# Order of the input loads and placing of the expert-weight prefetch in a fused attention and soft-MoE kernel

## The diff under test

SyncE's loop over the attention steps is rewritten. q and k of step i+2 are asked for ahead of v of step i. The 16 units of the ring are dealt out by a table: one each in steps 0 and 1, none in steps 2 to 5, one each in steps 6 to 16, three in step 17. Before, it was one each in steps 2 to 17.

```diff
+            units = {0: 1, 1: 1, QUANTA - 1: 3}
             for i in range(QUANTA):
-                if i > 1:
-                    load_v(i)
                 if i + 2 < QUANTA:
                     load_qk(i + 2)
                 if i > 1:
-                    prefetch(1)
+                    load_v(i)
+                prefetch(units.get(i, int(i > 5)))
```

## The program it belongs to

```python
q_c, k_c, v_c = (a.reshape(8, 8, 9, 64, 64) for a in (q, k, v))
attn = softmax(q_c @ k_c.T / 8)                  # per chunk of 64
x = heads_side_by_side(attn @ v_c)               # 4608 tokens x 512
logits = x @ phi                                 # 32 slots
slot_input = softmax(logits, axis=0).T @ x       # over all 4608 tokens
slot_out[e] = relu(slot_input[e] @ w1[e]) @ w2[e]   # 8 experts, 512x1024 and 1024x512
x2 = softmax(logits, axis=1) @ slot_out
out = maximum(maximum(x2 @ v1, x2 @ v2), x2 @ v3) @ w_out   # 512x768 three times, 768x512
```

## The kernel as it stood

| what | before |
|---|---|
| time, median of 3 runs | 387.96 us |
| profiled execution, its time | 388.17 us |
| profiled execution, its span | 386.3 us |
| TensorE / VectorE / ScalarE / GpSimd busy, share of the span | 93% / 58% / 44% / 18% |
| mean granted TensorE clock | 0.973 |
| bytes moved, mean rate | 78.00 MB, 202 GB/s |
| chain that ended last: TensorE / VectorE / DMA / issue | 67% / 16% / 6% / 6% |

### Profiler output for the unedited kernel

The page is one execution under the profiler, slowest core; times in us unless marked ns, Lnnn a source line. Parts: engine busy times, 40 slices in busy tenths (PEclk is TensorE's granted clock), DMA queues, the critical chain, the costliest instruction groups (busy, mean ns, idle before and its releaser), DMA issues.

```text
span 386.3 us, 10438 instructions
## 1 busy us (share of the span) xinstructions
PE 357.7 (93%) x4324; PEld 201.8 (52%) x4324; DVE 224.7 (58%) x406; ACT 169.8 (44%) x266; POOL 71.2 (18%) x80
## 2 busy tenths in 40 slices
PE   6786999999899879969996899999999999999997
PEld 3774879787877534323322344444444444444444
DVE  2694899999998645716686644544444444444400
ACT  1351645555555401126364535444444444444421
POOL 2000000000000010000003344333333333333310
PEclk9698999999999999997998999999999999999999
DMA  7787999999999729999800011111111111111122
GB/s 285 268 310 300 325 411 412 416 412 418 412 414 385 276 92 377 416 419 410 331 0 3 9 45 56 55 57 54 54 57 54 54 54 54 54 54 54 54 81 81
DMA packets 20793, 78.00 MB, mean 202 GB/s; under 512 B 2720, under 2 KB 2976, under 8 KB 16672
## 3 DMA queue, kind: packets, MB, share of 16 engines
q1 hardware_dynamic: 20768, 77.67, 51.5%
HBM read 68.22 MB, written 9.44 MB: 201 GB/s over the span
## 4 chain that ended last, share of the span: by engine, by line
PE 67%; DVE 16%; DMA 6%; issue 6%; ACT 3%; POOL 1%; SPq 0%; DVEq 0%; ACTq 0%
PE bank L648 33%; DMA ring<-experts 5%; PE pair_s L393 5%; PE pair_x L418 4%; DVE arena L739 3%; DVE rowmax L733 3%; PE pair_x L427 3%; PE pair_s L631 3%; PE pair_t L631 3%; PE pair_x L631 3%; PE pair_t L404 2%; DVE w_max L917 2%; DVE rowsum L712 2%; PE pair_x L582 2%; PE pair_x L554 2%
## 5 line engine op out<-in xcount | busy, mean ns | idle before, releaser
L648 PE MATMUL bank<-ring 128*128 128x512 f16 x630 | 145.7, 381 | 3.5 <-POOL ring L1173 3.3
L648 PEld LDWEIGHTS bank<-ring 128*128 128x128 f16 x630 | 61.4, 98 | 79.9 <-issue 6.7
L1173 POOL TENSOR_TENSOR ring<-ring 128x512 f16<-128x512 f32 x54 | 62.7, 1162 | 108.9 <-ACT ring L1086 108.9
L1086 ACT CAST ring<-ring 128x512 f16<-128x512 f32 x54 | 33.2, 617 | 55.2 <-DVE ring L953 55.2
L945 DVE SCALAR_TENSOR_TENSOR ring<-pair_s,ring 128x512 f32<-128x512 f32 x27 | 18.7, 691 | 42.7 <-ACT ring L1080 42.7
L945 DVE SCALAR_TENSOR_TENSOR ring<-pair_x,ring 128x512 f32<-128x512 f32 x27 | 18.7, 691 | 40.5 <-ACT ring L1080 40.3
L393 PE MATMUL pair_s<-arena 64*64 64x64 f32 x1152 | 29.5, 230 | 6.9 <-DVE arena L739 3.5
L418 PE MATMUL pair_x<-arena 64*64 64x64 f32 x1152 | 28.9, 227 | 4.5 <-issue 3.5
L393 PEld LDWEIGHTS pair_s<-arena 64*64 64x64 f32 x1152 | 27.1, 140 | 8.8 <-issue 8.4
L418 PEld LDWEIGHTS pair_x<-arena 64*64 64x64 f32 x1152 | 26.8, 137 | 5.6 <-issue 5.6
L733 DVE TENSOR_REDUCE rowmax<-pair_s 128x16 f32<-128x1024 f32 x18 | 22.0, 1220 | 12.3 <-PE pair_s L393 12.2
(11 more groups left out here) (136 smaller groups left out, 436.9 us busy)
## 6 DMA issues: line engine op xcount, KB each, us to landing
ring<-experts SPq DMA_DIRECT2D x29, 1024.0 KB, 10.2
arena<-qT SPq DMA_DIRECT2D x18, 512.0 KB, 6.4
arena<-kT SPq DMA_DIRECT2D x18, 512.0 KB, 7.8
arena<-v SPq DMA_DIRECT2D x18, 512.0 KB, 6.5
out<-ring SPq DMA_DIRECT2D x35, 256.0 KB, 2.0
arena<-w SPq DMA_DIRECT2D x12, 384.0 KB, 17.8
arena<-experts SPq DMA_DIRECT2D x3, 1024.0 KB, 8.7
work<-wout SPq DMA_DIRECT2D x1, 1024.0 KB, 6.6
```

The source lines that it names most:

```text
L648: mm = pe.matmul(bank[6 + m % 2][:, :], left, right, start=(r == 0), stop=(r == 3 * FB - 1))
L1086: act.copy(h_hi[par][:, f, :], h32[f % 2]).then_inc(hi_done, 1)
L1173: pool.tensor_tensor(h_lo[par][:, f, :], h32[f % 2], h_hi[par][:, f, :], ALU.subtract)\
```

## Forecast, written ahead of the run

Mid-attention, engines set the pace (of 12.44 us per two steps, VectorE busy 12.27, TensorE 12.34), with transfers full as well. 387.96 - 1.3 (late waits) - 1.8 (entry stall) = 384.9 us, between 382.0 and 388.4.

## Timing with the edit

The kernel now needs 0.59% less time.

The changed kernel takes 384.32 us, the median of 20 runs (381.15 to 386.99), against 387.37 us for 20 runs of the kernel before (383.61 to 390.25). The ratio is 0.9941, with a 95% interval of 0.9915 to 0.9967: 2.3 us faster, between 1.3 and 3.3 us. In every ratio here the slow runs, those over 1.5% above the fastest of the same kernel, are left out; the medians of all runs differ by 3.05 us. Both kernels spread over some 6 us from run to run, more than twice the gain; in the changed kernel the mean granted TensorE clock of a run goes from 0.969 in the longer runs to 0.991 in the shorter ones, so the parts of the gain are looked for in the traces and at equal clock.

What follows compares the result with a forecast made beforehand.

Steps and rivals of the forecast that it cites:

- The late waits: Late attention steps: asking for q and k some 1.3 us earlier, ahead of v, brings back 1.0 to 1.4 us.
- The stall at the loop's entry: Values of step 2: 3.67 us stall, read as code arriving late behind data; half of it, 1.8 us, comes back.
- with the units of steps 2 and 3 gone from before it: Loop's entry: without these units fewer bytes stand in the code's way, so half the 3.67 us stall goes.
- The units put into the last step: From 118.50 to 143.30 us: two units, 2.1 MB, fit ahead of the first expert; 6.1 MB moved, 10.3 possible.
- The rival for slower: Tail, written-out code: a 3.67 us stall there while the early one stays, 390.4 us; slower by over 0.3%: chance 0.12.
- what the attention stage gained carried on: After attention: its gain carries on, as the experts' transfers start with their first release.

Runs made afterwards that it cites:

- run 76: Not a follow-up run: the words say that up to 9 us both kernels had executed 76 matmuls, at full clock.

## Looking back

### Why the prediction was right

The prediction's time, 384.9 us, and its sign held: 384.32 us was measured, a ratio of 0.9941 (0.9915 to 0.9967). It forecast 3.1 us off a base of 387.96 us, the median of three runs; the ratio over 20 runs of each kernel gives 2.3 us, between 1.3 and 3.3.

The main cause is that TensorE waits less in the attention stage, in two places. In the traces four late steps went from 26.22 to 24.84 us, because q and k no longer come late. The two steps in the first pass of TensorE's hardware loop (the entry) went from 15.99 to 13.63 us at the same full clock, because TensorE stood 2.46 us there instead of 4.91 while its code arrived. The two steps behind the entry followed with 13.81 to 12.41 us: after the long stall TensorE ran partly at half clock, after the short one it did not. The stretch between, 42.82 us in both, is VectorE's pace (busy for 42.19).

- **The late waits, forecast at 1.0 to 1.4 us.** Right, 1.38 us in the trace. It was reasoned that a step asks for 2.62 MB where 2.57 MB can be moved, so that loads fall behind until TensorE waits 1.17 us for k. (The prediction's own working, 19.5 less 18.6 us, gives 0.9; it took 1.3.) k of that step landed at 102.96 us and its scores began at 103.03; in the changed kernel k landed 2.9 us ahead of them. With the order alone changed the four steps took 24.85 us, with the units alone moved 25.20: either part of the change nearly suffices, and in these steps the two do not add up. A page of the Trainium skill, Perfetto Trace Analysis, section Roofline, puts the ceiling of a lone core's 16 DMA engines at about 435 GB/s; the trace's 414 GB/s at a DMA share of 1.02 agrees that this stretch was full.
- **The stall at the loop's entry, forecast at 1.8 us back, half of 3.67.** That TensorE waits for late code held; that data in front of the code sets the wait held only in part. The stall itself shrank by 2.43 us, to 1.24, and the entry by 2.36, as a second wait of 1.24 us ahead of the scores of step 4 went and a new one of 1.22 in the scores of step 3 came. Units in steps 2 and 3 cost 0.55 to 1.44 us ahead of the scores of step 4, and nothing there without them; units in steps 0 and 1 cost 1.22 us in the scores of step 3, against 0.19 or nothing without them, and 0.47 to 1.02 us in the values of step 0, just ahead of the entry. The step that failed is that the large stall shrinks "with the units of steps 2 and 3 gone from before it": with no unit ahead of step 4 and v still first it was 3.15 us, with q and k first and the units left in place 3.67, and doubling the units left it at 3.39. Only the two parts together made it short, in one trace each: 1.24 us in the changed kernel and 2.06 with no unit ahead of step 4. In all eight traces the matmul that waited ran 2.2 to 2.5 us after a 16 KB packet of the instruction queue had begun, so the stall's length is how late that packet begins; what decides that is open. The Trainium skill's page Runtime: NRT & Kernel Launch, section Instruction fetch mechanics, says that an engine's code comes in 16 KiB blocks over a queue of its own and that the cost of a block's end is mostly hidden. The block size agrees with the 16 packets of 0.26 MB here; the cost was not hidden, at 1.2 to 3.7 us for the longest wait, and the measurement decides.
- **The units put into the last step, forecast to fit.** Right. From v of step 17 to the experts' first release took 24.75 us in the kernel before, and 24.75 in two kernels with three units in the last step and v first, where the transfers of the first 13 us were full (412 and 413 GB/s). The rival for slower, a new stall for code in the tail, didn't come about, but the tail of the kernel after was longer for another reason, below.
- **What the prediction put at nothing.** It counted neither the clock behind the entry, 1.40 us gained, nor the tail: in the kernel after the tail took 26.53 us instead of 24.75, 1.78 us lost, for its second half was partly at half clock. That the two nearly cancel is luck. So what the attention stage gained carried on only in part: in the traces v of step 17 was asked for 5.62 us sooner, the first release came 3.84 us sooner (143.29 to 139.45), and the spans differ by 3.1 us, as forecast but by other parts. The rows from v of step 17 on (stretch, length, busy times, granted clock, DMA share and GB/s last), of the kernel after:

```profile
112.92:125.90 12.98, 11.88 (x212) 8.30 (x212) 11.32 (x25) 6.51 (x10) 0.43 (x1) 1.00 0.96 389
125.90:139.45 13.55, 11.03 (x94) 5.05 (x94) 5.45 (x24) 1.72 (x3) 0.97 (x2) 0.87 0.57 222
```

and of the kernel with the units alone moved:

```profile
115.46:128.50 13.04, 12.05 (x212) 8.30 (x212) 11.24 (x24) 6.19 (x10) 0.43 (x1) 1.00 1.01 413
128.50:140.21 11.71, 9.19 (x94) 4.82 (x94) 5.22 (x23) 1.72 (x3) 0.97 (x2) 1.00 0.70 278
```

The same 94 matmuls, with fuller transfers, take 11.71 us at full clock and 13.55 at 0.87. The dip is no cost of the units: of the eight traced kernels four have it, two with one unit in the last step and two with three, and all eight have the same idle of 1.27 us ahead of the matmuls at which it falls. All four that dip have q and k first, and one kernel with q and k first does not (24.94 us); whether the order plays a part there is open. Over all runs compared the granted clock of the two kernels is alike, 0.9783 before and 0.9777 after, so the measured gain isn't a gain of clock.

At equal clock (by a fit over 109 runs that takes out 2.2 us for each 0.01 of mean granted clock) the parts agree with this account as far as the scatter lets them: 1.0 +- 0.8 us for the order alone, 1.1 +- 0.7 for the units alone, 2.1 +- 0.5 for both, and 3.8 +- 0.9 with the two early units also moved past the entry, the best kernel of all. With two units each in steps 2 and 3 the late waits were gone, and nothing was gained (0.2 +- 0.7 us): in its trace the entry was as long as before (15.92 us) and the tail took 26.46 us, half clock included. One trace is one execution; from v of step 2 to the experts' first release the one of the kernel after is 3.36 us shorter than the one of before, above the 2.1 us at equal clock and just above the 1.3 to 3.3 us of the ratio.

### What to carry to other kernels

When a load stream asks for a little more than the transfers can carry (here 2.62 MB a step against 2.57), the shortfall can show many steps later: here as a wait for k, which was asked for behind v, in step 15 of 18. Put first what is needed first, and keep filler loads for stretches that are not full. Filler was not free in the first pass of a hardware loop either: a 1 MB unit asked for there, or in the two steps ahead of it, went with waits for code of 0.5 to 1.4 us. And when a kernel spreads by 6 us from run to run, compare stretches between the same events of two traces, with their clocks, before believing a difference of 2 us in the medians; and compare all of them: the two that the prediction did not count held 1.40 us gained and 1.78 us lost.

### What the runs showed of the hardware

The start of the kernel differs by over 3 us between executions for no reason in the program. The kernel with the order alone changed, and the whole change with its early units in steps 2 and 3, issue the same loads in the same order and run the same instructions until step 4; the trace of the first is of a long execution, 389.67 us. From 9 to 20 us it had

```profile
9.00:20.00 11.00, 7.75 (x172) 7.29 (x176) 6.91 (x8) 3.02 (x3) 0.00 (x0) 0.55 0.82 268
```

and the second

```profile
9.00:20.00 11.00, 7.23 (x216) 6.68 (x216) 8.95 (x10) 4.14 (x4) 0.00 (x0) 1.00 0.90 331
```

The granted clock was 0.55 in one, mostly the lower level of 1.2 GHz, and 1.00 in the other, the level of 2.4 GHz; the values of step 0 were done at 21.26 and at 17.87 us. Up to 9 us both had run 76 matmuls, at full clock. Over the 109 runs compared 0.01 of mean clock goes with 2.2 us.

Code that arrives late is visible: a single 16 KB packet of the instruction queue, and one matmul at the end of a batch of 64 that begins 1.2 to 3.7 us after the others, with no semaphore between them, and 2.2 to 2.5 us after the packet began. The wait can cost more than its length, when the clock falls after it: in the six traces where it was 2.33 to 3.67 us the next two steps had a granted clock of 0.72 to 0.89 and took 13.6 to 16.3 us, in the two where it was 1.24 and 2.06 us they ran at full clock and took 12.3 and 12.4.
